# Turning a 512x8 gate matrix on VectorE in place of a DMA, with reordered v loads, sink copies and low parts

### Which function is being tuned?

```python
# q, k, v: (4, 8, 768, 64); x: 3072 tokens x 512
scores = where(is_sink | in_window, scale * q @ k.T, -1e9)
x = softmax(scores) @ v                          # heads side by side: (3072, 512)
x = ((x @ w1) * (x @ w2) @ w3) @ w_out           # 512 -> 1024 -> 1024 -> 512
logits = x @ w_gate + modality_bias[modality_id] # w_gate: (512, 8)
e = argmax(logits); gate = softmax(logits)[e]
out[t] = gate * relu(x[t] @ ew1[e]) @ ew2[e]     # ew1: (8, 512, 1024), ew2: (8, 1024, 512)
```

### Which lines change?

- The gate matrix (512x8, 128 partitions x 32 values in the SBUF) is turned in 32x32 blocks by one VectorE instruction, stored to DRAM as 128 rows of 128 bytes, and brought into the order of gate_T by four DMAs; the DMA that turned it element by element goes.
- v of a tile is fetched ahead of the x, q and k transfers that used to come before it.
- In batches 1 to 3 the high part of the sinks' v is copied by ScalarE.
- In the mask step one predicated copy serves two heads instead of one.
- The low parts of chunks 2 and 3 go from GpSimd to VectorE (`POOL_LO`); expert 7's logits come sooner in the group.
- In the last stage the second tile of the second unit is loaded over ScalarE's queue, and some steps change their order.

```diff
-            return (2 * g + (e > 4) if e in (0, 1, 4, 5, 6, 7) else 0) + 1 + (slot_of[e] == GATE_TURNED)
+            return (2 * g + (e > 4) if e in (0, 1, 4, 5, 6, 7) else 0) + 1 + 5 * (slot_of[e] == GATE_TURNED)
-        POOL_LO = (2, 3, 5, 6)
+        POOL_LO = (5, 6)
...
@@ sync: start
             load_v(tiles[2])
+            sp.wait_ge(bias_ready, 2)
+            sp.dma_start(gate_blocks[:, :], gate_32[:, :]).then_inc(gate_in[GATE_TURNED], 16)
             sp.wait_ge(w3T_full, 4)
...
             load_v(tiles[3])
-            sp.dma_start(gate_T[:, :], w_gate.rearrange("d e -> e d"), allow_slow_non_contiguous=True).then_inc(gate_in[GATE_TURNED], 16)
+            sp.wait_ge(gate_in[GATE_TURNED], 16)
+            for b in range(4):
+                sp.dma_start(gate_T.rearrange("e (c b j) -> b e c j", c=KD, b=4)[b],
+                             gate_blocks.rearrange("(b c e) j -> b e c j", b=4, c=KD)[b]).then_inc(gate_in[GATE_TURNED], 16)
...
@@ sync: load_next and the groups
-                if t.no + 1 < TILES:
-                    load_v(tiles[t.no + 1])
...
+                load_v(tb)
                 store_x(ta)
                 load_x(ta)
                 load_next(ta)
...
+                load_v(tc)
                 store_x(tb)
                 load_next(tb)
                 load_x(tb)
 
+                if tc.no + 1 < TILES:
+                    load_v(tiles[tc.no + 1])
                 store_x(tc)
...
@@ sync: second unit, and scalar: after unit_h(0, 2, k)
-            for tile in range(2):
-                sp.wait_ge(X_full[tile], 1)
-                load_quarters(first * REGION + EXPERT_ROWS + tile * P, tile)
+            sp.wait_ge(X_full[0], 1)
+            load_quarters(first * REGION + EXPERT_ROWS, 0)
...
+            act.wait_ge(X_full[1], 1)
+            second_rows = routed[bass.ds(first * REGION + EXPERT_ROWS + P, P), :]
+            for part in range(4):
+                act.dma_start(x_in[32 * part:32 * part + 32, 1, 0:DM].rearrange("j (f m) -> j f m", f=4),
+                              second_rows[:, P * part:P * part + P].rearrange("(f j) m -> j f m", f=4)).then_inc(slot_in[1], 16)
+            act.dma_start(x_in[:, 1, DM:ROW], second_rows[:, DM:ROW]).then_inc(slot_in[1], 16)
...
@@ scalar
+            def take_v_sinks(b):
+                act.wait_ge(v_sink_own, b + 1)
+                act.wait_ge(attn_full, QB * b + 1)
+                act.wait_ge(v_sink_ready, b)
+                copy(v_sink[:, :], v_sink_raw[:, :]).then_inc(v_sink_hi, 1)
...
                 if g > 0:
                     for j in range(GT):
                         logit(g - 1, 6, j)
+                if tb.i == 1 and tb.b > 0:
+                    take_v_sinks(tb.b)
                 mlp_uT(g, 3)
+                mlp_a(g, 4)
                 exps(tb, 0)
-                mlp_a(g, 4)
...
@@ vector: biases
                 ve.wait_ge(bias_ready, 1)
+                ve.transpose(gate_32[:, :], gate_sb[:, :, :].rearrange("p c e -> p (c e)")).then_inc(bias_ready, 1)
...
@@ vector: take_v_sinks and mask_scores
-                ve.wait_ge(attn_full, QB * b + 1)
-                ve.tensor_copy(v_sink[:, :], v_sink_raw[:, :]).then_inc(v_sink_hi, 1)
+                if b == 0:
+                    ve.wait_ge(attn_full, 1)
+                    ve.tensor_copy(v_sink[:, :], v_sink_raw[:, :]).then_inc(v_sink_hi, 1)
...
+                two_heads = [P, 2, 2, HALF]
                 for odd in range(2):
-                    for hh in range(2):
-                        at = hh * REACH + SEEN + SINKS
-                        seen_own = sbank[g][odd][:, at:at + HALF].unsqueeze(1).broadcast_to([P, 2, HALF])
-                        cp = ve.copy_predicated(halves(scores[:, 4 * g + odd + 2 * hh, SINKS:]), mine, seen_own)
+                    seen_own = sbank[g][odd][:, 0:2 * REACH].rearrange("p (h n) -> p h n", h=2)[:, :, SEEN + SINKS:]
+                    cp = ve.copy_predicated(scores[:, 4 * g + odd:4 * g + odd + 3:2, SINKS:].rearrange("p h (a n) -> p h a n", a=2),
+                                            mine.unsqueeze(1).broadcast_to(two_heads), seen_own.unsqueeze(2).broadcast_to(two_heads))
...
@@ vector: order in a group
                 mlp_uT(g, 0)
+                if g > 0:
+                    logit(g - 1, 7, 0)
+                    logit(g - 1, 7, 1)
                 mlp_u(g, 1)
                 if g > 0:
-                    logit(g - 1, 7, 0)
+                    logit(g - 1, 7, 2)
                 mlp_uT(g, 1)
-                if g > 0:
-                    logit(g - 1, 7, 1)
-                    logit(g - 1, 7, 2)
                 take_probsT(ta, 0)
                 take_probsT(ta, 1)
                 turn_qk(tb)
                 mlp_u(g, 2)
+                mlp_uT(g, 2)
...
                 mlp_u(g, 3)
+                mlp_uT(g, 3)
```

More of the change, by code:

```diff
@@ L70, in build @@
     gate_T = nc.dram_tensor("gate_T", (E, DM), F32, kind="Internal").ap()
+    gate_blocks = nc.dram_tensor("gate_blocks", (P, 32), F32, kind="Internal").ap()
     ctx = ExitStack()
@@ L168, in build @@
         unread = sb("unread", [P, DM], BF16)
+        gate_32 = sb("gate_32", [P, 32])
         gate_sb = sb("gate_sb", [P, KD, E])
@@ L632, in load_gate @@
                 if g == 0 and e < 4:
-                    sp.wait_ge(gate_in[GATE_TURNED], 16)
+                    sp.wait_ge(gate_in[GATE_TURNED], 16 * 5)
                 elif e in (5, 6):
@@ L1007, in _ @@
                 if g > 0:
-                    for j in range(GT):
-                        product(g - 1, 5, j)
+                    for e in (5, 6):
+                        for j in range(GT):
+                            product(g - 1, e, j)
                 next_tile(tb)
-                mlp_uT(g, 2)
-                if g > 0:
-                    for j in range(GT):
-                        product(g - 1, 6, j)
-                mlp_uT(g, 3)
                 normalise(tb, 0)
@@ L1312, in unit_x, with unit_h @@
                 mm.then_inc(X_full[tile], 1)
-            def unit_h(u, tiles, k):
+            def unit_h(u, tiles, k, chunks=range(KD)):
                 o, n = h_banks[k % 4], tiles * P
@@ L1321, in unit_h @@
                     pe.wait_ge(h_lo, 8 * u + k)
-                if k == 0:
+                if k == 0 and 0 in chunks:
                     for tile in range(tiles):
                         pe.wait_ge(X_lo[tile], u + 1)
-                for c in range(KD):
+                for c in chunks:
                     if k == 0:
@@ L1329, in unit_h @@
                                   xT_hi[:, c, 0:n], xT_lo[:, c, 0:n], c == 0, c == KD - 1)
-                mm.then_inc(h_full, 1)
+                if KD - 1 in chunks:
+                    mm.then_inc(h_full, 1)
             def unit_y(u, tile, chunks=range(KF)):
@@ L1471, in _ @@
             last_gates(1)
-            unit_h(0, 2, 0)
+            unit_h(0, 2, 0, (0, 1))
             last_turned(2)
+            unit_h(0, 2, 0, (2, 3))
+            last_gates(2)
             unit_h(0, 2, 1)
-            last_gates(2)
             unit_h(0, 2, 2)
@@ L1827, in _ @@
             act.wait_ge(x2_full, TILES)
+            last_turned(2)
             unit_h(0, 2, 0)
-            last_turned(2)
             unit_h(0, 2, 1)
@@ L1836, in _ @@
                 unit_h(0, 2, k)
+            first = act.value_load(first_i[0:1, 0:1], min_val=0, max_val=E - 1)
+            for r in row_sent:
+                act.wait_ge(r, TILES // GT * 16)
+            act.wait_ge(gates_done, 1)
+            act.wait_ge(X_full[1], 1)
[4 more added lines that the diff above has]
+            act.dma_start(x_in[:, 1, DM:ROW], second_rows[:, DM:ROW]).then_inc(slot_in[1], 16)
             unit_x(1, 0)
@@ L2299, in _ @@
             take_w3T(2)
+            fold_parts(0)
             mask_scores(t[0], 0)
             mask_scores(t[0], 1)
-            fold_parts(0)
             sums(t[0], 0)
             sums(t[0], 1)
+            fold_parts(1)
             take_w3T(3)
-            fold_parts(1)
             take_probsT(t[0], 0)
@@ L2421, in _ @@
                     mlp_uT(g, k)
-                if k == 0:
+                if k == 1:
                     for j in range(GT):
@@ L2437, in _ @@
             unit_h(0, 2, 0)
+            route_choice(g)
             unit_h(0, 2, 1)
-            route_choice(g)
             unit_h(0, 2, 2)
-            unit_w2(0, 1, 2)
             take_rank(g)
@@ L2489, in _ @@
             ve.tensor_copy(ends_i[:, :], mark_e).then_inc(ends_known, 1)
+            unit_w2(0, 1, 2)
+            unit_h(0, 2, 4)
             unit_w2(0, 1, KD - 1)
-            unit_h(0, 2, 4)
             op(ve.tensor_reduce(pairs_of, tiles_a[:, :, 1::2], AX.X, ALU.add))
```

### Where does the old version spend its time?

One profiled execution on the slowest core, in us unless ns is written; L12 is line 12 of the kernel. 1 busy time (PEld: TensorE's weight loads), 2 busy tenths in 40 slices (PEclk: granted clock), 3 DMA queues, 4 the chain that ended last, 5 costly groups with the idle time before them and its releaser, 6 DMA issues.

```text
span 968.4 us, 21612 instructions
## 1 busy us (share of the span) xinstructions
PE 877.0 (91%) x7340; PEld 788.8 (81%) x7340; DVE 653.4 (67%) x1509; ACT 449.2 (46%) x1132; POOL 374.7 (39%) x449
## 2 busy tenths in 40 slices
PE   7799753898899998999898999999999999999996
PEld 6688653787799787799787799788888999999994
DVE  6577322678667677677578677533778877777775
ACT  4345221454455463454464464543335544555555
POOL 2351210375585574585475585652110011100001
PEclk9999885999999998999899999999999999999999
DMA  8544895223233322323322324115156111621211
GB/s 237 155 148 127 4 102 190 68 83 88 91 86 89 101 84 88 100 78 100 101 72 88 99 78 120 57 55 183 58 154 218 43 43 54 217 62 48 52 45 34
DMA packets 104736, 94.37 MB, mean 97 GB/s; under 512 B 55878, under 2 KB 78920, under 8 KB 104648
## 3 DMA queue, kind: packets, MB, share of 16 engines
q1 hardware_dynamic: 100168, 79.58, 32.1%
q0 software_dynamic: 4192, 13.66, 3.8%
q10 hardware_dynamic: 288, 0.00, 0.0%
HBM read 67.73 MB, written 25.56 MB: 96 GB/s over the span
## 4 chain that ended last, share of the span: by engine, by line
PE 62%; DVE 9%; issue 8%; SPq 7%; POOL 6%; DMA 4%; ACT 3%; DVEq 0%; POOLq 0%; ACTq 0%
SPq L720 4%; PE acc_b L372 4%; PE acc_b L374 4%; PE acc_b L373 4%; PE acc_a L372 4%; PE acc_a L374 3%; PE acc_a L373 3%; PE misc L366 3%; PE misc L367 3%; PE misc L368 3%; PE attn L366 2%; PE attn L368 2%; PE attn L367 2%; PE acc_a L366 2%; POOL padding L986 2%
## 5 line engine op out<-in xcount | busy, mean ns | idle before, releaser
L372 PE MATMUL acc_b<-xT_w,w 128*128 128x384 f32 x256 | 90.9, 355 | 41.3 <-DVE ab L2144 40.3
L1063 POOL DMA_INDIRECT out<-row_out,ids_i x24 | 25.4, 1058 | 219.4 <-DVE row_out L2272 210.8
L1536 ACT ACTIVATE ew<-raw_e 128x1024 fp32r (+1 forms) x92 | 93.3, 1051 | 13.6 <-issue 11.2
L934 POOL TENSOR_TENSOR scores<-scores,row_inv 128x256 f32<-128x256 f32 x96 | 64.1, 688 | 89.7 <-DVE row_inv L2092 73.0
L372 PE MATMUL acc_a<-xT_w,w 128*128 128x384 f32 x256 | 89.4, 349 | 3.2 <-ACT ab L1536 2.6
L374 PE MATMUL acc_b<-xT_w,w 128*128 128x384 f32 x256 | 89.0, 348 | 0.0
L373 PE MATMUL acc_b<-xT_w,w 128*128 128x384 f32 x256 | 88.9, 347 | 0.0
L372 PEld LDWEIGHTS acc_b<-xT_w,w 128*128 128x128 f32 x256 | 50.1, 196 | 45.4 <-DVE ab L2144 41.9
L374 PE MATMUL acc_a<-xT_w,w 128*128 128x384 f32 x256 | 86.6, 338 | 0.0
L373 PE MATMUL acc_a<-xT_w,w 128*128 128x384 f32 x256 | 86.5, 338 | 0.0
L1562 ACT ACTIVATE scores<-scores,neg_max 128x132 f32<-128x132 f32 x192 | 75.0, 394 | 14.9 <-DVE neg_max L2082 14.9
(11 more groups left out here) (405 smaller groups left out, 3050.8 us busy)
## 6 DMA issues: line engine op xcount, KB each, us to landing
raw_e<-in_moe_w SPq DMA_DIRECT2D x24, 512.0 KB, 8.2
raw<-in_moe_w SPq DMA_DIRECT2D x16, 512.0 KB, 5.5
gate_rows<-gate_T SPq DMA_DIRECT2D x30, 256.0 KB, 4.3
x_in<-routed SPq DMA_DIRECT2D x100, 64.0 KB, 1.9
v_nat<-in_v SPq DMA_DIRECT2D x24, 256.0 KB, 3.1
x_mid<-x_out SPq DMA_DIRECT2D x24, 256.0 KB, 2.1
x_in<-x_mid SPq DMA_DIRECT2D x24, 256.0 KB, 2.9
q_nat<-in_q SPq DMA_DIRECT2D x80, 64.0 KB, 2.3
```

Of the source, the lines that this page charges most:

```text
L372: pe.matmul(o, w_hi, x_hi, start=start, stop=False, skip_group_check=True)
L934: pool.tensor_tensor(p, p, row_inv[:, at].unsqueeze(2).broadcast_to([P, 4, HALF]), ALU.mult).then_inc(probs_normal, 1)
L1536: return act.activation(o, i, ACT.Copy)
```

### What were the times without the change?

| | before |
|---|---|
| median of 3 runs | 965.1 us (963.51 to 966.16) |
| profiled execution: its own time / span in the profile | 970.02 us / 968.4 us |
| TensorE matmul busy | 877.0 us (91%) |
| VectorE / ScalarE / GpSimd busy | 653.4 us (67%) / 449.2 us (46%) / 374.7 us (39%) |
| 98 to 113 us: TensorE busy, granted clock, DMA share, GB/s | 8.89 us, 0.96, 0.93, 1 |
| 113 to 128 us: the same | 14.68 us, 0.81, 0.92, 32 |
| 128 to 157 us: the same | 6.55 us, 0.69, 0.88, 166 |
| 142 to 150 us: GB/s in four slices of 2 us | 315, 375, 350, 383 |
| transfers issued from 70 to 150 us | gate_T 16 KB x1; padding 2056 KB x2 and 257 KB x1 |

### Faster or slower?

The kernel now needs 7.2% less time.

| | before | after |
|---|---|---|
| median of the runs made together | 965.6 us (963.5 to 980.6, 4 runs) | 896.0 us (895.0 to 896.6, 4 runs) |
| ratio, 95% interval | | 0.9285 (0.9266 to 0.9304) |
| span of the profiled execution | 968.4 us | 894.3 us |
| TensorE matmul busy | 877.0 us (91%) | 862.1 us (96%) |
| mean granted clock of TensorE | 0.963 | 0.987 |

One of the four runs of the kernel before (980.6 us) fell in a slower state of the chip; the other three have 965.1 us as their median, and the ratio and what follows go by them. The kernel became 69.1 us faster. The forecast was 929 us, with 919 to 941 as its range: the direction was right and the size was half of what came.

What follows compares the result with a forecast made beforehand. TensorE carries the kernel (busy 877.0 of 968.4 us), but SyncE's DMA queue limits where the change acts. 965.1 - 32 (waits) - 4 (clock) - 1 (steady groups) + 1 (queueing) = 929 us, range 919 to 941.

Steps and rivals of the forecast that it cites:

- 26.3 + 5.8 = 32 us of TensorE's waits: TensorE's 26.3 us wait for VectorE and 5.8 us ahead of the sinks' product, in the choked DMA stretch; both removed.
- 4 us of clock: Granted clock of 0.69 to 0.81 around the stall recovers in part: 4 us more gained.
- 1 us of queueing: Loss set against the gains: 1 us of queueing behind the padding stores.
- The issue row of 38.8 us: SyncE's DMA queue: two padding stores hold its issuing for 38.8 us from 90.19, behind the element-wise gate transpose.
- the padding's own 13 us: The 4.4 MB of padding stay, need about 13 us at 315 to 383 GB/s, through before that tile's x is ready.
- v ahead of q and k counted as nothing: Steady groups: fetching v ahead of q and k was counted as gaining nothing.
- +10 us for VectorE: Steady groups: VectorE takes sixteen low parts of 0.65 us from GpSimd, 10 us; within a net 1 us gained.
- fewer predicated copies: Steady groups: each tile drops from eight copies of 0.3 us to four of about 0.45; within a net 1 us gained.
- the cast's removal: Steady groups: the sinks' copies go to ScalarE; counted within a net 1 us gained.
- The case that the forecast feared: Merged copies of 0.9 us add 29 us, low parts 10, on VectorE: 972 us; slower by over 0.3% had chance 0.03.

### Why the forecast had the direction right and half of the size

The change made the kernel 69.1 us faster (965.1 to 896.0 us); 929 us had been forecast, a gain of 36 us. The forecast was about right for the one part that it was built on, the gate matrix, and gave nothing or next to nothing to three others.

**The main cause: the gate matrix was turned by a DMA of 4,096 elements of 4 bytes each.** With only the turn moved to VectorE the kernel took 931.2 us where it had taken 968.2, 37 us less. The forecast for this part was 26.3 + 5.8 = 32 us of TensorE's waits and 4 us of clock, less 1 us of queueing. Both waits went; against them the later waits for v grew by 1.1 us. The clock was worth twice what was forecast: 8.1 us less busy time of the same matmuls (mean granted clock 0.963 to 0.982). The 4 us had no working behind them, so that 36 against 37 us is partly luck. While the elements drained, the DMA engines of the kernel before looked like this, in two lines of the DMA view from 100 to 113 us (packets and bytes; then queue, packets, MB and share of the 16 engines' time):

```profile
DMA packets 1754, 0.01 MB, mean 1 GB/s; under 512 B 1754, under 2 KB 1754, under 8 KB 1754
...
q1 hardware_dynamic: 1754, 0.01, 95.2%
```

13 us x 16 engines x 0.952 / 1,754 = 0.11 us for each 4-byte packet. From 142 to 150 us of the same run the 1,405 packets of that queue, 2 KB each at the mean, took 0.09 us each (8 us x 16 x 0.994 / 1,405). So a 4-byte packet cost as much as one of 2 KB. The Trainium skill, on the page "DMA: Bandwidth & Descriptors", section "Why small descriptors are slow (HBM only)", puts the slowness of small descriptors down to a cost per packet and per descriptor that does not shrink with the bytes. This trace agrees in that; it does not show what the 0.11 us are made of. The page "VectorE: DVE Perf Modes" of the Trainium skill, section "The three transpose paths", says that VectorE turns 32x32 blocks only. That is why short rows must still be brought into order by DMA here; it takes 2.83 us of issue.

**The profile's row named the padding as what held the queue; the elements ahead of it did.** The forecast put the two together. The issue row of 38.8 us stood on the padding stores. With the padding moved behind the next tile's transfers and the elements left, the row moved to the store of x (10.85 us), and the kernel took 954.1 us, 14 us less than before. With the padding left and the elements gone the padding's two large stores issued in 1.07 us. The forecast took the padding's own 13 us as harmless once the elements were away, which held. Cost was not in proportion to the elements: with half of them the kernel took 955.6 us, only 12.7 of the 37 us. Part of it came after them. From 130 to 140 us the kernel before moved no packet under 2 KB any more, and yet the padding's packets took 0.46 us each, five times what they took from 142 us on (10 us x 16 x 1.158 / 403):

```profile
DMA packets 403, 0.83 MB, mean 83 GB/s; under 512 B 0, under 2 KB 0, under 8 KB 403
...
q1 hardware_dynamic: 403, 0.83, 115.8%
```

Why, no run shows.

**First step that failed: v ahead of q and k counted as nothing. It is worth 15.5 to 19.6 us.** Added to the gate turn it brought 19.6 us (931.2 to 911.7); taken out of the changed kernel it cost 15.5 us (896.0 to 911.5). In the kernel before, v of the tile in work was issued behind the store of x and eight transfers for a later tile. In six tiles TensorE stood for up to 2.7 us, 13.5 us in all, at the product ahead of which it waits for v, and the profile named "issue" as the releaser. It was the largest wait of the steady groups, and the forecast gave no account of it. "Issue" is what the profile writes where it can name nothing; of the semaphores that the product waits for, v's was the one left: in the tile looked at TensorE started 3.1 us after v's issue, which is v's usual time to landing, and with v fetched earlier these waits went. Each short stop came with lost clock: TensorE's busy time fell by 6.5 us more when they went (mean clock 0.982 to 0.991).

**Second step that failed: the start was not priced.** Taking VectorE's low part of the folded weights ahead of the first masks is worth about 5 to 7 us (911.7 to 905.0 us by the medians, 4.9 us by the profiled spans), of which TensorE's waits are 3.8 us (4.9 us went, 1.1 us came). It was overlooked in the diff.

**Third step that failed: the group's new order was read as moved work, +10 us for VectorE, and the logits' place as nothing.** The order is worth 7.9 us (903.6 to 895.7): the low parts on VectorE alone 0.8 us, which is within the scatter, and expert 7's logits one or two steps sooner 7.3 us more. TensorE's waits for the turned probabilities and for q, 3.9 us, went with the logits' move. The 10 us for VectorE did not come: it was busy for 651.5 us with the low parts and 654.9 without, because its cast of the sinks' v and the step behind it became shorter at the same time (5.2 to 1.1 us, three times).

**Right, with the reason:** fewer predicated copies and the cast's removal hardly matter. The merged copy takes 0.45 us (two took 0.30 us each), as forecast, and brought 1.4 us; the sinks' copy on ScalarE brought nothing (897.0 against 895.7 us). The case that the forecast feared, 972 us with merged copies of 0.9 us each, did not come, and no run showed VectorE's busy time as the limit.

Sum of the parts: 37.0 + 19.6 + 6.7 + 1.4 + 7.9 = 72.6 us, and about nothing for sinks and last stage together. It starts from 968.2 us for the kernel before as it ran beside the first of them, where the result's own runs have 965.1. Why the kernel before runs some us higher in one set of runs than in another stays open; its runs spread over 10 to 12 us within a set, those of a kernel that turns the whole gate matrix on VectorE over 1 to 6 us.

What was left, and taken: the VectorE step on the sinks' v stood where it waited 4.6 us in each of three batches. Moved six steps down in VectorE's order, behind the masks and the fifth product, with ScalarE's half of it later too, the kernel took 879.3 us, 16.7 us below the changed one.

### What carries over to other kernels?

A DMA engine share near one at 1 GB/s was a transfer of single elements here; count the packets, and charge them with everything that stands behind them in the queue, for the issue row names what waits. When TensorE's waits are summed, a wait with no releaser is a question (which transfer landed just then, and how far behind others was it issued?), not noise. An in-order engine can be reordered with profit by what the next engine is waiting for, even when its busy time stays nearly the same.

### What did the runs show of the hardware?

- A 4-byte packet took 0.11 us of one DMA engine, with 16 of them in use, and a packet of 2 KB 0.09 us; right behind the 4-byte packets those of 2 KB took 0.46 us for a while.
- Short stops of TensorE, up to 3.2 us each, came with a lower mean granted clock: 0.980 with the late v and 0.987 without; 0.998 once three stops of some 4 us had gone too. Their price was larger than their sum: 19.6 us for 14.6 us of stops in six tiles.
- The predicated copy took 0.30 us for 128 values a partition and 0.45 us for 256, from which one estimates about 0.15 us for each instruction and 0.15 us for each 128 values.
- VectorE's cast of the sinks' v (96x512) took 3.5 us in three of four batches, and 0.42 us once the low parts of chunks 2 and 3 had gone from GpSimd to VectorE.
